# Splitting the weights in place, and a new order for the lead-in of a fused attention, conv-gate and MLP kernel

## The chip, the cores and the metric

The kernel runs on one core of a Trainium2 chip. The metric is the device time of one execution in microseconds (us); three executions are known of the kernel before, and one more under the profiler.

The engines, as the profile names them: PE is TensorE's matrix multiplication, PEld its weight loads, DVE is VectorE, ACT is ScalarE, POOL is GpSimd and SP is SyncE, which here only starts transfers. Each engine works through its own list of instructions in order and waits on semaphores for the others.

## What is computed

Four sequences of 768 tokens, eight heads of 48 channels. All of it is float32.

```python
# 1: gated linear attention, a recurrence over the tokens of each head
state = alpha[:, :, t, :, None] * state + einsum('bhd,bhe->bhde', k[:, :, t], v[:, :, t])
y[:, :, t] = einsum('bhd,bhde->bhe', q[:, :, t], state)
x = y as (batch, tokens, 384)
# 2: a gated layer, 384 -> 1024 -> 384
h = maximum(x @ w_in, 0)
conv = three taps over neighbouring tokens, per channel (conv_w)
x = (h * sigmoid(conv)) @ w_out
# 3: layer norm and MLP with a residual, 384 -> 1536 -> 384
xn = (x - mean(x)) / sqrt(var(x) + 1e-6) * g_ln
out = x + maximum(xn @ w_ch1, 0) @ w_ch2
```

## The kernel before

**Precision.** A float32 product in the MLP is made from rounded halves (type fp32r): each operand is held as hi, the rounded value, and lo, what is left of it, and three matmuls hi x hi, hi x lo, lo x hi are added. So each of the four weights is held twice in SBUF, as name_hi and name_lo.

**Weights.** They come in 22 pieces: six of w_in (128 x 512), four of w_out, six of w_ch1 and six of w_ch2 (128 x 768 each, for w_ch1 three blocks of 256 columns). For a piece, ScalarE starts the transfer into one of ten staging buffers ("stage", line 510); ScalarE copies it rounded to name_hi ("piece", lines 528 and 532); GpSimd subtracts hi from the staged values and writes name_lo ("piece", lines 479 and 484). The staging buffers lie in memory that the MLP uses later (scratch, the x2 and g buffers, cv), so a stage waits for the subtraction that last read its buffer, and several MLP steps of the first window wait for subtractions.

**The norm's folding.** Layer norm's mean and gain are folded into w_ch1: ScalarE multiplies the staged tile's three blocks by g_ln ("gain", line 518, three instructions), TensorE takes the mean over the 384 rows with a matrix of 1/384 (even) into one PSUM bank ("mean", line 988, three float32 matmuls, each two instructions), VectorE subtracts that mean from the whole tile in one instruction (centre, line 620), and only then the tile is split.

**Attention in chunks.** The 4 x 768 tokens are 24 chunks of 128. For one chunk there are the steps "a" (alpha turned on TensorE for the first six chunks, line 798, then the running product on VectorE, line 665, and the products at the chunk's end, line 672), "inv" (the reciprocal of the products in four quarters, line 685), "qk" (q and k turned, lines 813 and 814, and scaled, lines 692 and 694; for later chunks transposes on VectorE, lines 697 to 707), "sc" (scores on TensorE, line 830; copied by ScalarE, line 547; masked by GpSimd, line 491), "kt" (scaled keys turned, line 842, copied, line 551), "out" (outputs, lines 866 and 856), "upd" (the state's update, line 886), "state" (VectorE, lines 634 to 641) and "x" (the output split into xt_hi, line 555, and xt_lo, line 715).

**Stages.** The lead-in (lead_in) runs chunks 0 to 3 and most of the weights' work. "keep" steps in it are filler matmuls of the identity (line 995) whose result is not used: 60 of them, two instructions each. Eight windows of 384 tokens follow (window). The first half of a window is the gated layer: for each of eight tiles of 128 channels hid (line 905 to 907), ScalarE's relu and middle tap (lines 565 and 573), two taps on VectorE (line 724), the sigmoid (line 577), the product and its split (lines 731, 740, 742) and proj (lines 926 to 931). "cx" splits its result into x2_hi and x2_lo (lines 585 and 746). The second half is the MLP: twelve tiles z (lines 946 to 952), their split (lines 596 and 764), and proj2 (lines 975 to 980), each of nine matmuls; then "res" adds the rows (line 770), and ScalarE starts the stores. Three later chunks are laid among these steps by a table (beside in window). A second table (with_pieces) puts the remaining weight pieces into the first window.

**What sets the order.** Every engine walks the same plan, a list of (step, number) written out by the two functions, and picks the steps it has a part in. The plan's order is thus the order of every engine's list; there is no other planner. SyncE's list of loads (load_decays, load_keys, load_values, move_rows) is written out separately. Chunks 0 to 3 alternate between two sets of PSUM banks and two buffers of alpha and of the scaled keys; v, q and k have one buffer each, and a load waits until the chunk before has been turned (q, k) or used (v).

## Time and profile before

| | us |
|---|---|
| median of three executions | 652.45 |
| lowest and highest | 650.73 and 653.33 |
| profiled execution | 652.63 |
| its span | 650.7 |
| TensorE busy in the span | 634.3 (97%) |
| VectorE busy | 521.8 (80%) |
| ScalarE busy | 235.4 (36%) |
| GpSimd busy | 84.8 (13%) |

The span runs from the first to the last instruction of the profiled execution. The windows' first hid matmuls start at 50.7, 135.5, 211.2, 285.9, 361.7, 435.7, 511.4 and 582.1 us. Matmuls overlap and their ends are modelled, so a full PE column means that TensorE always had work, not that it was at its peak. A share of a whole span mixes stages; the readings below are made stage by stage.

### The profile page before, as it was taken

What the parts mean: (1) busy time and instruction counts of PE and PEld (TensorE: products, weight loads), DVE (VectorE), ACT (ScalarE), POOL (GpSimd) and SP (SyncE); (2) the same over time, 40 slices, a digit from 0 to 9 for tenths busy, and PEclk for the clock granted to TensorE, in tenths of its full rate; (3) what the DMA queues carried; (4) which work ended last, traced back from release to release, by engine and by line L of the source; (5) the groups of instructions that cost most, each with busy time, mean ns of one, the idle gap of its engine ahead of it and who ended that gap; (6) DMA issues with size and microseconds to landing.
All of it is one profiled execution on the core that took longest, in us unless ns stands there. A gap on an engine that the chain in (4) does not pass through costs nothing.

```text
span 650.7 us, 12896 instructions
## 1 busy us (share of the span) xinstructions
PE 634.3 (97%) x5141; PEld 606.9 (93%) x5141; DVE 521.8 (80%) x952; ACT 235.4 (36%) x470; POOL 84.8 (13%) x109
## 2 busy tenths in 40 slices
PE   6999989999999999999999999999999999999998
PEld 5898879999999999999999999999999999999897
DVE  6888986889988899789988899879997889239513
ACT  2576442244322542234322443215422343215310
POOL 1567231200001000010001000110000100010001
PEclk9999989999999999999999999999999999999999
DMA  8952214720253212630144202630135201110020
GB/s 190 267 129 61 84 43 85 157 86 1 50 129 87 66 38 32 164 99 1 40 105 102 85 9 52 149 105 18 39 64 143 86 2 22 28 37 1 5 33 36
DMA packets 123237, 47.65 MB, mean 73 GB/s; under 512 B 86799, under 2 KB 122410, under 8 KB 123178
## 3 DMA queue, kind: packets, MB, share of 16 engines
q1 hardware_dynamic: 113696, 34.23, 23.9%
q10 hardware_dynamic: 9482, 12.60, 5.8%
q8 instruction: 40, 0.66, 0.4%
q14 instruction: 19, 0.16, 0.1%
HBM read 37.37 MB, written 4.72 MB: 65 GB/s over the span
## 4 chain that ended last, share of the span: by engine, by line
PE 72%; DVE 19%; issue 3%; ACT 3%; SPq 2%; DMA 1%; ACTq 0%; DVEq 0%; POOL 0%; POOLq 0%
PE bank L946 8%; PE bank L947 7%; PE bank L952 7%; PE bank L976 7%; PE bank L980 6%; DVE cv L724 6%; PE bank L975 6%; PE bank L830 3%; PE bank L856 3%; PE bank L926 3%; DVE cv L731 3%; PE bank L931 3%; PE bank L927 3%; DVE g_lo L742 2%; PE bank L866 2%
## 5 line engine op out<-in xcount | busy, mean ns | idle before, releaser
L596 ACT ACTIVATE g_hi<-bank 128x384 fp32r<-128x384 f32 x96 | 47.5, 495 | 179.9 <-PE bank L952 179.9
L946 PE MATMUL bank<-x_hi,w_ch_hi 128*128 128x384 f32 x288 | 100.4, 349 | 0.6 <-ACT x_hi L585 0.6
L724 DVE SCALAR_TENSOR_TENSOR cv<-h,small_t,cv 128x384 f32<-128x384 f32 x128 | 83.0, 652 | 21.2 <-ACT cv L573 14.2
L947 PE MATMUL bank<-x_hi,w_ch_lo 128*128 128x384 f32 x288 | 97.0, 337 | 0.0
L764 DVE SCALAR_TENSOR_TENSOR g_lo<-bank,g_hi 128x384 fp32r<-128x384 f32 x96 | 52.1, 544 | 49.4 <-ACT g_hi L596 49.3
L976 PE MATMUL bank<-w_ch_lo,g_hi 128*128 128x384 f32 x264 | 88.9, 337 | 0.0
L975 PE MATMUL bank<-w_ch_hi,g_hi 128*128 128x384 f32 x264 | 88.2, 334 | 0.0
L491 POOL TENSOR_SCALAR_AFFINE_SELECT sc<-sc 128x512 f32<-128x512 f32 x48 | 31.4, 677 | 396.9 <-ACT sc L547 396.9
L685 DVE RECIPROCAL k_main<-decay 128x128 f32<-128x128 f32 x88 | 75.2, 909 | 3.3 <-PE bank L830 1.7
L926 PE MATMUL bank<-g_hi,w_out_hi 128*128 128x384 f32 x192 | 66.6, 347 | 4.5 <-DVE g_hi L740 4.1
L952 PE MATMUL bank<-x_lo,w_ch_hi 128*128 128x384 f32 x288 | 66.0, 337 | 0.0
L905 PE MATMUL bank<-xt_hi,w_in_hi 128*128 128x386 f32 x192 | 65.5, 341 | 0.2 <-DVE xt_lo L715 0.2
L907 PE MATMUL bank<-xt_hi,w_in_lo 128*128 128x386 f32 x192 | 65.2, 340 | 0.0
L906 PE MATMUL bank<-xt_lo,w_in_hi 128*128 128x386 f32 x192 | 65.1, 339 | 0.0
L927 PE MATMUL bank<-g_hi,w_out_lo 128*128 128x384 f32 x192 | 64.6, 336 | 0.0
L980 PE MATMUL bank<-w_ch_hi,g_lo 128*128 128x384 f32 x264 | 60.0, 335 | 0.0
L565 ACT ACTIVATE h<-bank 128x385 f32<-128x385 f32 x64 | 31.1, 486 | 78.2 <-PE bank L907 39.9
L946 PEld LDWEIGHTS bank<-x_hi,w_ch_hi 128*128 128x128 f32 x288 | 54.0, 188 | 3.2 <-ACT x_hi L585 0.9
L947 PEld LDWEIGHTS bank<-x_hi,w_ch_lo 128*128 128x128 f32 x288 | 54.2, 188 | 0.0
L952 PEld LDWEIGHTS bank<-x_lo,w_ch_hi 128*128 128x128 f32 x288 | 51.5, 188 | 0.1
L975 PEld LDWEIGHTS bank<-w_ch_hi,g_hi 128*128 128x128 f32 x264 | 49.6, 188 | 0.0
L976 PEld LDWEIGHTS bank<-w_ch_lo,g_hi 128*128 128x128 f32 x264 | 49.6, 188 | 0.0
(121 smaller groups left out, 1154.8 us busy)
## 6 DMA issues: line engine op xcount, KB each, us to landing
a_in<-in_alpha_dram SPq DMA_DIRECT2D x72, 96.0 KB, 2.3
q_in<-in_q_dram SPq DMA_DIRECT2D x72, 96.0 KB, 2.5
k_in<-in_k_dram SPq DMA_DIRECT2D x72, 96.0 KB, 2.6
v_in<-in_v_dram SPq DMA_DIRECT2D x24, 192.0 KB, 3.1
scratch<-scratch SPq DMA_DIRECT2D x128, 36.0 KB, 2.0
out_dram<-scratch ACTq DMA_DIRECT2D x24, 192.0 KB, 2.6
scratch<-in_moe_w_ch_dram ACTq DMA_DIRECT2D x9, 384.0 KB, 3.8
k_in<-in_k_dram SPq DMA_DIRECT2D x6, 192.0 KB, 4.6
```

Source lines behind the costliest of these rows:

```text
L685: nc.vector.reciprocal(k_hat(u)[:, cols], decay[u % 2][:, cols]).then_inc(inv_done, 1)
L724: nc.vector.scalar_tensor_tensor(out=cv[:, n % LAG, :], in0=h[:, tiles1(g, n) % NH, w + tap:w + tap + W], scalar=taps[:, tap, n:n + 1], in ...
L905: pe.matmul(dst, hi[:, wcols], xt_hi[:, c, o:o + WH], start=c == 0, stop=False)
L907: ins = pe.matmul(dst, lo[:, wcols], xt_hi[:, c, o:o + WH], start=False, stop=c == CT - 1)
L926: pe.matmul(ps_acc[c][:, 0:W], hi[:, wcols], g_hi[:, f % LAG, :], start=f == 0, stop=False)
L927: pe.matmul(ps_acc[c][:, 0:W], lo[:, wcols], g_hi[:, f % LAG, :], start=False, stop=False)
L946: pe.matmul(dst, hi[:, wcols], x2_hi[:, c, :], start=c == 0, stop=False)
L947: pe.matmul(dst, lo[:, wcols], x2_hi[:, c, :], start=False, stop=False)
L952: ins = pe.matmul(dst, hi[:, wcols], x2_lo[:, c, :], start=False, stop=c == CT - 1)
L975: pe.matmul(ps_acc[j][:, 0:C], part, hi[:, wcols], start=f == 0, stop=False)
L976: pe.matmul(ps_acc[j][:, 0:C], part, lo[:, wcols], start=False, stop=False)
L980: ins = pe.matmul(ps_acc[j][:, 0:C], part, hi[:, wcols], start=False, stop=False)
```

## The change

- **Split in place.** The staging buffers are gone. The memory of the four name_lo tensors is first named "loaded" (raw): a piece is loaded there, rounded into name_hi, and GpSimd writes the remainder over the raw values. The transfers have one semaphore a piece and wait for no buffer. GpSimd's subtractions have one common semaphore, counted in their order.
- **Gain in the centring.** ScalarE's scalings are gone. TensorE takes the mean with g_ln/384 (shares, made by one small VectorE instruction) as the stationary operand; VectorE does raw * gain - mean in three instructions of 128 x 256, one a block. The mean has two banks in the lead-in and bank 0 in the first window.
- **Second buffers.** v, q and k have a second buffer for the odd chunks of the lead-in (in scratch), and SyncE's loads are in a new order.
- **Lead-in.** A new order written out stage by stage, with 28 fillers instead of 60; half of chunk 3's reciprocals stand ahead of chunk 1's state; the last transfers are started at the lead-in's end. Three of the six w_ch1 tiles are centred there, three in the first window beside hid 5, 6 and 7.
- **First window.** Chunk 4's reciprocals, q and k, scores and outputs, and all of chunks 5 and 6, stand later, among the w_ch tiles; so do the splits of the w_ch1 and w_ch2 pieces.

```diff
@@ lead_in
+        plan = [("keep", 4), ("a", 0)] + inverses(0, 0, 1, 2, 3) + [("qk", 0), ("small", 0), ("a", 1), ("keep", 8)]
+
+        plan += [("sc", 0), ("kt", 0)] + inverses(1, 0, 1, 2, 3) + [("qk", 1)]
+        plan += several("piece", IN[0:2]) + [("stage", CH1[0])] + several("stage", OUT[0:2])
+        plan += [("a", 2), ("keep", 6), ("out", 0), ("upd", 0), ("state", 0), ("x", 0)]
+        plan += several("piece", IN[2:5]) + several("stage", OUT[2:4]) + [("keep", 8)]
+
+        plan += [("sc", 1), ("kt", 1)] + inverses(2, 0, 1, 2, 3) + [("qk", 2)]
+        plan += [("piece", IN[5]), ("piece", OUT[0])] + several("stage", CH1[1:3]) + [("stage", CH2[0])]
+        plan += [("a", 3), ("keep", 2), ("out", 1)] + inverses(3, 0, 1) + [("upd", 1), ("state", 1), ("x", 1)]
+
+        plan += [("sc", 2), ("kt", 2), ("mean", CH1[0])] + inverses(3, 2, 3) + [("qk", 3), ("border", 0)]
+        plan += several("piece", OUT[1:3]) + several("stage", CH1[3:5])
+        plan += [("out", 2), ("upd", 2), ("centre", CH1[0]), ("state", 2), ("x", 2)]
+
+        plan += [("sc", 3), ("kt", 3), ("a", 4), ("mean", CH1[1]), ("centre", CH1[1]), ("piece", OUT[3]), ("piece", CH2[0])]
+        plan += [("out", 3), ("upd", 3), ("x", 3), ("mean", CH1[2]), ("centre", CH1[2]), ("state", 3), ("piece", CH1[0])]
+        plan += [("stage", CH1[5])] + several("stage", CH2[1:6])
         return plan
@@ with_pieces
+        beside = {("hid", 5): [("mean", CH1[3]), ("centre", CH1[3])],
+                  ("hid", 6): [("mean", CH1[4]), ("centre", CH1[4])],
+                  ("hid", 7): [("mean", CH1[5]), ("centre", CH1[5])],
+                  ("proj", 7): [("piece", CH1[1])],
+                  ("cx", CT - 1): [("piece", CH1[2]), ("piece", CH2[1])],
+                  ("z", 1): [("piece", CH1[3])],
+                  ("z", 2): [("piece", CH2[2])],
+                  ("z", 4): [("piece", CH1[4])],
+                  ("z", 5): [("piece", CH2[3])],
+                  ("z", 6): [("piece", CH1[5])],
+                  ("z", 7): [("piece", CH2[4])],
                   ("z", 9): [("piece", CH2[5])]}
@@ window
+        if g == 0:
+            beside = {("gate", 2): inverses(A)[:1], ("gate", 3): inverses(A)[1:2],
+                      ("cx", CT - 1): inverses(A)[2:],
+                      ("z", 0): [("qk", A)],
+                      ("proj2", 0): [("sc", A), ("kt", A)],
+                      ("z", 3): [("a", Bc)],
+                      ("proj2", 1): [("out", A), ("upd", A), ("state", A), ("x", A)] + inverses(Bc),
+                      ("z", 5): [("qk", Bc)],
+                      ("proj2", 3): [("a", Cc)],
+                      ("proj2", 4): [("sc", Bc), ("kt", Bc)] + inverses(Cc),
+                      ("proj2", 5): [("out", Bc), ("upd", Bc), ("state", Bc), ("x", Bc)],
+                      ("z", 9): [("qk", Cc)],
+                      ("proj2", 7): [("a", An)],
+                      ("proj2", 8): [("sc", Cc), ("kt", Cc)] + inverses(An),
+                      ("proj2", 10): [("out", Cc), ("upd", Cc), ("state", Cc), ("x", Cc)],
+                      ("proj2", 11): [("qk", An)]}
@@ buffers
+        with nc.sbuf_tensor("loaded", [P, sum(cols for name, cols in WEIGHTS)], F32) as loaded:
+            pass
...
+            wts[name] = [None, sb(name + "_lo", [P, cols], F32R)]
+            raw[name] = loaded[:, taken:taken + cols]
...
+        k_alt = scratch[:, 0:HB]
+        v_alt = scratch[:, HB:2 * HB].rearrange("p (h e) -> p h e", e=HP)
+        q_early = [q_in, scratch[:, 2 * HB:3 * HB]]
+        k_early = [k_in, scratch[:, 3 * HB:4 * HB]]
@@ centre (VectorE)
-                means = ps_mean[:, 0:CW].unsqueeze(1).broadcast_to([P, CT, CW])
-                nc.vector.tensor_tensor(held, held, means, ALU.subtract).then_inc(centred, 1)
+                for c in range(CT):
+                    held = raw[name][:, c * F2 + first:c * F2 + first + CW]
+                    nc.vector.scalar_tensor_tensor(out=held, in0=held, scalar=gain[:, c:c + 1], in1=ps_mean(t)[:, 0:CW],
+                                                   op0=ALU.mult, op1=ALU.subtract).then_inc(centred, 1)
@@ mean (TensorE)
+                pe.wait_ge(s_stage[n], 16)
+                if t == 0:
+                    pe.wait_ge(shares_done, 1)
+                elif t == 2:
+                    pe.wait_ge(centred, CT)
+                elif t == BEFORE_MLP:
+                    pe.wait_ge(decay_done, AHEAD + 2)
+                elif t > BEFORE_MLP:
+                    pe.wait_ge(centred, CT * t)
@@ loads (SyncE)
+            load_keys(1)
+            load_decays(2)
+            load_values(1)
+            load_keys(2)
+            load_decays(3)
+            load_keys(3)
+            load_decays(4)
+            load_values(2)
+            load_keys(4)
+            load_values(3)
+            load_decays(5)
+            load_values(4)
+            load_keys(5)
@@ constants (GpSimd)
-            for held, unused in ((a_early[0], 1.0), (a_early[1], 1.0), (k_in, 0.0), (q_in, 0.0)):
+            for held, unused in ((a_early[0], 1.0), (a_early[1], 1.0), (k_early[0], 0.0), (q_early[0], 0.0),
+                                 (k_early[1], 0.0), (q_early[1], 0.0)):
...
-            nc.gpsimd.memset(even[:, :], 1.0 / C).then_inc(s_const, 1)
@@ first transfers (ScalarE)
+            act.wait_ge(q_loaded[0], 16)
+            for n in IN[3:6]:
+                stage_piece(n)
```

## Rows read from the trace of the kernel before

**Rows 1.** Windows view, core 0: stretch, length, busy us (instructions) by engine, PEclk, DMA, GB/s
```profile
0.00:50.70 50.70, 44.49 (x549) 39.85 (x550) 40.29 (x76) 25.03 (x48) 24.24 (x35) 1.00 0.77 192
50.70:86.60 35.90, 31.52 (x184) 29.08 (x188) 31.74 (x49) 19.59 (x34) 16.82 (x10) 0.99 0.24 67
86.60:135.50 48.90, 48.90 (x438) 46.54 (x438) 38.06 (x69) 14.42 (x29) 9.71 (x11) 0.97 0.43 95
135.50:162.50 27.00, 26.94 (x164) 26.30 (x163) 23.34 (x45) 13.82 (x27) 0.59 (x1) 1.00 0.13 42
162.50:211.20 48.70, 48.70 (x476) 46.47 (x474) 43.28 (x77) 12.71 (x27) 5.00 (x9) 1.00 0.39 88
...
88.00:89.00 1.00, 1.00 (x28) 0.93 (x24) 1.00 (x3) 0.64 (x1) 0.28 (x1) 0.50 0.00 0
```

**Rows 2.** Chain of waits: start us, us, what; third and fourth chunk, two later pieces
```profile
28.47 1.98 PE bank L995 x16
30.45 1.09 PE bank L830 x16
31.54 0.58 PE bank L842 x4
33.00 1.30 PE bank L988 x6
...
36.08 0.79 PE bank L866 x24
36.87 0.87 PE bank L856 x32
37.74 0.60 PE bank L886 x16
...
88.06 1.69 PE bank L856 x32
...
112.84 0.52 PE bank L980 x3
```

**Rows 3.** Timeline of the lead-in, VectorE: start us, us, engine, line, operation
```profile
20.40 3.38 DVE L685 RECIPROCAL k_main<-decay 128x128 f32<-128x128 f32 x4
...
25.26 1.36 DVE L665 TENSOR_TENSOR_SCAN decay<-bank,ident 128x128 f32<-128x128 f32 x4
...
29.11 1.61 DVE L638 TENSOR_TENSOR state<-state,ends 128x384 f32<-128x384 f32 x1
...
44.63 0.95 DVE L620 TENSOR_TENSOR early<-early,bank 128x768 f32<-128x768 f32 x1 [0.46 <-PE bank L988]
```

**Rows 4.** Timeline, hid and proj halves of the first and the second window
```profile
83.36 1.86 POOL L484 TENSOR_TENSOR w_ch_lo<-scratch,w_ch_hi 128x768 fp32r<-128x768 f32 x1 [2.51 <-ACT w_ch_hi L532]
...
83.56 2.07 DVE L742 TENSOR_TENSOR g_lo<-cv,g_hi 128x384 fp32r<-128x384 f32 x1
...
142.52 0.44 PE L926 MATMUL bank<-g_hi,w_out_hi 128*128 128x384 f32 x1
...
151.11 1.33 DVE L724 SCALAR_TENSOR_TENSOR cv<-h,small_t,cv 128x384 f32<-128x384 f32 x2
```

**Rows 5.** Timeline, end of the first window, VectorE and ScalarE
```profile
128.86 0.55 DVE L756 BATCH_NORM_STATS2 stats<-scratch 128x6 f32<-128x384 f32 x1
...
131.99 1.09 DVE L697 STREAM_TRANSPOSE q_hat<-q_in 128x512 f32<-128x512 f32 x1
...
135.70 1.66 DVE L770 SCALAR_TENSOR_TENSOR scratch<-bank,rstd,scratch 128x384 f32<-128x384 f32 x3
...
137.83 0.49 ACT L565 ACTIVATE h<-bank 128x385 f32<-128x385 f32 x1 [6.35 <-DVE scratch L770]
```

**Rows 6.** Timeline, TensorE, with the idle time before a piece and its releaser
```profile
15.83 0.63 PE L798 MATMUL bank<-ident,a_in 128*128 128x128 f32 x4 [1.63 <-ACT k_row L551]
...
83.58 0.45 PE L926 MATMUL bank<-g_hi,w_out_hi 128*128 128x384 f32 x1 [1.47 <-DVE g_hi L740]
...
609.76 0.44 PE L946 MATMUL bank<-x_hi,w_ch_hi 128*128 128x384 f32 x1 [0.58 <-ACT x_hi L585]
```

More of the change, by code:

```diff
@@ L58, in gated_attention_conv_mlp_kernel @@
             by_name[name].append((name, t, t * n, per * n, view[:, t:t + per, :]))
-    SLOTS = ("S0", "S1", "S2", "S3", "X0", "X1", "X2", "G0", "G1", "C0")
-    order = [("w_in", "G0"), ("w_in", "G1"), ("w_in", "C0"), ("w_in", "S0"), ("w_in", "S1"), ("w_in", "S2"),
[3 rows of a table removed]
-    taken = {name: iter(by_name[name]) for name in by_name}
-    pieces = [next(taken[name]) for name, slot in order]
-    slot_of = [slot for name, slot in order]
-    turn_of = [slot_of[:i + 1].count(slot_of[i]) for i in range(len(order))]
+    pieces = [piece for name in ("w_in", "w_out", "w_ch1", "w_ch2") for piece in by_name[name]]
     NPIECE = len(pieces)
-    assert NPIECE == sum(len(v) for v in by_name.values())
     number = {(name, t, first): i for i, (name, t, first, m, src) in enumerate(pieces)}
     IN, OUT, CH1, CH2 = range(0, 6), range(6, 10), range(10, 16), range(16, 22)
+    BEFORE_MLP = 3
     AHEAD = 3
@@ L78, in lead_in @@
     def lead_in():
-        plan = [("keep", 4), ("a", 0)] + [("inv", (0, i)) for i in range(NI)] + [("qk", 0), ("small", 0), ("a", 1), ("keep", 8)]
-        beside = {0: [("stage", n) for n in IN[3:6]] + [("piece", IN[0]), ("piece", IN[1])],
-                  1: [("stage", OUT[0]), ("stage", OUT[1]), ("piece", IN[3]), ("piece", IN[4])],
-                  2: [("border", 0), ("mean", CH1[0]), ("stage", CH1[4]), ("stage", CH1[5]), ("stage", OUT[3]),
-                      ("piece", OUT[0]), ("piece", OUT[1])],
-                  3: [("mean", CH1[2]), ("piece", CH1[0]), ("piece", CH1[1])]}
@@ L86, in lead_in @@
-        behind = {0: [("piece", IN[2])] + [("stage", n) for n in CH1[0:3]],
-                  1: [("piece", IN[5]), ("gain", CH1[0]), ("gain", CH1[1]), ("stage", CH1[3]), ("stage", OUT[2])],
-                  2: [("mean", CH1[1]), ("gain", CH1[2]), ("gain", CH1[3]), ("piece", OUT[2]), ("gain", CH1[4]), ("gain", CH1[5])],
-                  3: [("mean", CH1[3]), ("piece", OUT[3]), ("piece", CH1[2])]}
-        for u in range(AHEAD + 1):
-            plan += [("sc", u), ("kt", u)] + [("inv", (u + 1, i)) for i in range(NI)]
-            if u < AHEAD:
-                plan.append(("qk", u + 1))
-            plan += beside[u]
-            if u + 2 <= AHEAD + 1:
-                plan.append(("a", u + 2))
-            plan += [("keep", 6), ("out", u), ("upd", u), ("state", u), ("x", u)] + behind[u]
-            if u < AHEAD:
-                plan.append(("keep", 8))
@@ L192, in gated_attention_conv_mlp_kernel @@
         gain = small_t[:, TAPS * FT1:NSM]
+        shares = sb("shares", [P, CT])
         HELD = NP * M * D
@@ L261, in a_slot, with loads, values, ps_mean @@
             return n % 2 if n <= AHEAD else 0
+        def loads(n):
+            return [a_slot(u) for u in range(n + 1)].count(a_slot(n))
+        def values(n):
+            return v_alt if a_slot(n) else v_in
+        def ps_mean(t):
+            return bank[6 + t % 2] if t < BEFORE_MLP else bank[0]
         def k_hat(n):
@@ L291, in gated_attention_conv_mlp_kernel @@
         q_scaled = sem("q_scaled")
-        v_loaded = sem("v_loaded")
+        v_loaded = [sem(f"v_loaded{i}") for i in range(2)]
         a_turned = sem("a_turned")
@@ L506, in stage_piece @@
                 name, t, first, m, src = pieces[n]
[L507 to L519 removed]
+                held = raw[name].rearrange("p (t n) -> p t n", t=CT)[:, :, first:first + CW] if name == "w_ch1" else (
+                    raw[name][:, first:first + m].rearrange("p (t n) -> p t n", t=src.shape[1]))
@@ L539, in run @@
                         stage_piece(n)
-                    elif what == "gain":
-                        scale_piece(n)
                     elif what == "piece":
@@ L644, in run @@
                 for what, n in plan:
-                    if what == "mean":
+                    if what == "centre":
                         centre(n)
@@ L789, in a @@
                     return
-                pe.wait_ge(a_loaded[a_slot(n)], 16 * ([a_slot(u) for u in range(n + 1)].count(a_slot(n))))
+                pe.wait_ge(a_loaded[a_slot(n)], 16 * loads(n))
                 before = same_banks_before(n)
```

153 lines of the change are left out of this document (55 added, 98 removed), and 3 rows, old and new, of the table order.

## The prediction

> **What bounds the kernel now.** I read the table of windows first, because it separates the stages [rows 1]. In the lead-in (0 to 50.7 us) TensorE is busy 44.5 us of 50.7 and VectorE 40.3. The first window's hid and proj half (50.7 to 86.6) takes 35.9 us, the same half of the second window 27.0. The z and proj2 halves take 48.9 and 48.7, with TensorE busy throughout. From the second window on nothing is left to win for this change, since TensorE is busy 26.9 of 27.0 and 48.7 of 48.7 us: the change can act on the first 135.5 us only.
>
> The chain of waits says what the lead-in is made of [rows 2]: one chunk costs TensorE 1.09 (scores) + 0.58 (keys turned) + 0.79 + 0.87 (outputs) + 0.60 (update) us; a mean of a w_ch1 tile costs 1.30; eight filler matmuls (16 records) cost 1.98 us, 0.2475 each, and they stand in the chain, so they are on the path. VectorE's own list [rows 3] gives the reciprocals (3.38 a chunk), the scan (1.36, with 0.2 for the ends behind it 1.55) and the subtraction of means (0.95 a tile of 768 elements; q_hat and k_hat have 512, so I estimate 0.63 each, 1.25 a chunk). Its state product took 1.61 us at 29.11 beside a GpSimd subtraction, against 0.56 without one.
>
> **Lead-in.** Removed: 60 fillers become 28, 32 x 0.2475 = 7.9 us of TensorE, all on the path. ScalarE loses 18 scalings with gain; they were beside other work, so I price them at nothing. The transposes of chunk 4's q and k leave for the first window (eight, at about the 0.6 for four of the keys: I take 0.9, as they run back to back). Added: three memsets for the second buffers, less the one of even, ahead of ident on GpSimd, at some 0.14 us each 0.3 us at the very start, where TensorE waits for ident; one small VectorE product (shares), hidden. The centring becomes three scalar_tensor_tensors of 128x256 in place of one 128x768. No row has that shape; the 128x768 at 0.95 bounds it from below, three times half of line 724's pair of 128x384 (1.33, [rows 4]), 2.0, from above. I take 0.4 each, 1.2 a tile, near the first, since it reads means from PSUM as that row does.
>
> I lay the new order out from the end of the second chunk's update: at 28.47 before [rows 2], 1.0 earlier for two fillers instead of six, 0.3 later for the start, so 27.8. TensorE then has, without a filler: scores and keys of chunk 2 (1.7), a mean (1.3), q and k of 3 (0.9), out and update (2.3), scores and keys of 3 (1.7), a of 4 (0.6), a mean (1.3), out and update (2.3), a mean (1.3): 13.4, to 41.2. VectorE from 20.7 (20.40 and the 0.3): inv 2 3.4, qk 1.25, a 1.55, inv 3 3.4, state 1.1, x 0.5, qk 1.25, centre 1.2, state 1.1, x 0.5, a 1.55, centre 1.2, x 0.5: 18.5, to 39.2, plus some 0.3 of waits for transposes. Two state products may be stretched by GpSimd by 1.05 each and the small products by 0.5. So the two engines end within 1 us, and the first hid starts at 42.0 (bounds 41.2, TensorE alone; 45, every stretch and a late transfer). Gain 50.7 - 42.0 = 8.7. The transfers: SP now sends k, q and v of chunk 1 without a wait and w_in's last three pieces go out at about 6 us; in its new order SP waits for the turned k and q before v, which is not late. ScalarE's in-order list holds x of chunk 1 behind the piece w_out 0, loaded at about 17 us and needed at 25; I take it as there, and a late one costs what is missing up to 3 us.
>
> **First window, hid and proj.** The undisturbed form is the second window's 27.0, less keys and scores of its chunk (1.7): 25.3. Three means add 3.9. Start: in the second window proj 0 starts 7.0 after hid 0 [rows 4]; here the table load and six transfers issued on ScalarE just ahead of h put g_hi later: 7.8 against 6.3 of hid work, so 1.5 to 1.8 of waiting; I take 1.8. New wait: the mean of w_ch1 4 waits for the centring of 3 (one bank). VectorE ends the taps of f=5 at 152.4, 9.9 after proj 0 started [rows 4]; TensorE ends hid 5 6.35 after it. Two quarters of chunk 4's reciprocal (1.7) and the centring (1.2) make VectorE 6.4 late after hid 5, while TensorE asks for the mean after 1.3 + 1.55 + 1.6 = 4.45: a wait of 2.0. Behind it stand proj 3 and all of TensorE. Gone: GpSimd's seven subtractions beside the taps. In the old trace the one at 83.36 stretched g_lo to 2.07 us from some 0.56 [rows 4]; three taps were stretched likewise. One comes back: the piece after proj 7 lies beside the last g_lo, 0.5. Sum 25.3 + 3.9 + 1.8 + 2.0 + 0.5 = 33.5 against 35.9: gain 2.4.
>
> **First window, z and proj2.** The outputs of chunk 4 no longer lie between proj 7 and z 0. The last window has no chunk there either, and TensorE waited 0.58 us for x_hi [rows 6]; with x_lo I take 0.75. A z or proj2 step is nine matmuls, three take 0.52 us [rows 2], so 1.57. 24 steps 37.7; chunk 4 whole (qk 0.9, scores and keys 1.7, out and update 2.3), a of 5 0.6, qk of 5 0.9, scores and out of 5 2.8, chunk 6 3.2: 50.1. Before it was 48.9 with 1.7 of half clock, so this half grows by 2.0 with the wait at x_hi. GpSimd's nine pieces lie beside operations that read PSUM or are reciprocals, which the trace shows unstretched (0.95 for the mean subtraction, 3.38); price nothing, upper bound 1.5 (one g_lo's stretch) each on VectorE, of which most has slack.
>
> The tail is the new bound. The last chunk of the window is moved from proj2 7 to proj2 10 and chunk 7's q and k from z 11 to proj2 11. Counted from z 0: TensorE ends z 9 after 17 steps of 1.57 and 9.2 of chunk work, at 35.9; its relu and g_lo take 1.0, and only then, at 36.9, may VectorE start q and k of chunk 6, which take 3.7 (131.99 to 135.70, [rows 5]); then a of 7 (1.10 + 1.37 + 0.17), a g_lo 0.5, three statistics (0.88 each), reciprocals 3.4, g_lo of z 11: 50.3. TensorE is at proj2 11 at 50.1 - 1.57 = 48.5: a wait of 1.8. VectorE goes on with state, x, q and k of 7 (4.8) and the three residual rows (1.66), to 56.8; ScalarE, whose list has the stores ahead of h, starts h 0 at 57.3, 5.4 after hid 0 instead of 2.35 (135.48 to 137.83). hid 2 waits for it, and proj 0 of window 2 comes 3.1 late. Lost: 1.8 + 3.1 = 4.9.
>
> **Sum.** Start of hid 0: -8.7. First half -2.4. Second half: +0.75 + 50.1 + 1.8 - 48.9 = +3.75. Late h 0: +3.1. Together -4.25. Half clock: the new waits (2.0 in front of a mean, 2.7 behind hid 1) are longer than the 1.47 and 0.79 that stood ahead of the old stretch at 86.4 (the 1.47 in [rows 6]); one such stretch costs 1.7 (3.4 us at 0.5, one us of it in [rows 1]), and in the lead-in a wait of 1.63 had none behind it [rows 6]. I count 0.15 of one, +0.25, since the waits that I have on paper may each turn out shorter: -4.0. The profiled execution took 652.63 with a span of 650.7 and 1.9 around it; it lies 0.2 over the median of the three runs. So 652.45 - 4.0 = 648.4.
>
> **The rivals.** (a) VectorE is not late at the tail: the q and k of chunk 6 start without z 9, or GpSimd's end of contention gives VectorE the 4.9 back. Then -4.25 - 4.9 = -9.15: 643.3. For it speaks VectorE's load in that half, about 44 of 52 us; against it, the written order. (b) The lead-in doesn't shorten as laid out: transfers crowd (the DMA engines were at 0.77 over the whole lead-in, [rows 1], and more is asked of them sooner), ScalarE stands at w_out 0 and GpSimd's masks stand behind three pieces; 3 us of the 8.7 go: 651.4. (c) The other side: the clock. Without fillers TensorE's short chunk operations are all there is between waits in the lead-in. If its clock falls to 1.2 GHz from 27.8 on, the 13.4 us of work become 13.4 x 1.69/0.87 = 26 by the same group of matmuls at half clock in the old trace (line 856, 1.69 at 88.06 against 0.87, [rows 2]), of which VectorE's waits hide little: hid 0 at 52 instead of 42, so -4.25 + 10 = +5.75: 658; with the fall in only one chunk of the two (+6), +1.75: 654. It decides from 8 us of work at half clock on. Against it: my layout has TensorE busy nearly throughout.
> The Trainium skill, page "TensorE: Matmul & The Clock Gate", Part 1, says that the throttled clock is the default and that activity releases it, which is the argument for the fillers that this change takes away. By that rule case (c) is what follows as soon as my layout is wrong on how densely TensorE is fed; by the row at 15.83 [rows 6], where 1.63 us of waiting left the clock at its higher level, nothing follows.
>
> **Numbers.** Forecast 0.47 (645.5 to 650), (a) 0.18, (b) 0.22, (c) 0.13. The range that leaves out 2 in 10 is 643 to 654, taking in both bounds of the centring (-1.5 to +4.8 us of VectorE's time over six tiles against the 1.2 taken) and of the start (41.2 to 45). Under 0.5% (3.3 us) a measurement tells nothing from no change. Faster by more (below 649.2): all of (a) and most of the forecast, 0.56; slower (above 655.7): 0.09 from (c); the rest, 0.35, within.
>
> **What would show it.** Right: hid 0 at 41 to 43 us; no filler in the chain behind 27 us; a wait of TensorE at the second mean of the window; a wait for g_lo at its last proj2; residual rows starting 4 to 5 us after hid 0 of window 2, and h 0 behind them. Wrong: a clock under 1.0 in 25 to 42 us, hid 0 later than 45, ScalarE or TensorE waiting for a transfer there, windows from the third on unlike those before.

## The result, and the profile after

The changed kernel took 648.05 us (median of 8 runs, 647.41 to 650.28) against 650.84 us for the kernel before (8 runs beside it, 650.29 to 653.63). The ratio is 0.9948 with a 95% interval of 0.9933 to 0.9963: about half a per cent faster. The profiled execution took 650.28 us with a span of 648.5; that of before took 652.63 with 650.7.

One thing is needed to read these times. Both kernels have stretches of 3.4 us at half clock (1.2 GHz) in some executions and not in others, and each costs 1 to 2 us. Of the 8 runs of the changed kernel, the four with a mean granted clock of 1.0 took 647.41 to 647.71, the three at 0.997 648.38 to 648.75, and the profiled one, at 0.994, 650.28. Runs of the kernel before at 0.999 or 1.0 mostly took 650.2 to 651.9. So at full clock the change is worth about 3.3 us, and the profiled execution of after carries two half-clock stretches (9.7 to 13.2 and 136.0 to 139.4) against one of before.

The table of windows of the changed kernel, core 0, split where [rows 1] split that of before; the columns are the same (stretch, length, busy time by engine with instructions, PEclk, DMA share, GB/s):

```profile
0.00:42.80 42.80, 35.75 (x471) 31.19 (x471) 35.77 (x73) 17.02 (x29) 23.29 (x37) 0.96 0.90 230
42.80:76.00 33.20, 29.75 (x162) 28.35 (x162) 29.42 (x56) 14.56 (x26) 3.78 (x2) 1.00 0.20 68
76.00:77.60 1.60, 0.93 (x6) 0.61 (x5) 0.61 (x2) 1.13 (x4) 0.00 (x0) 1.00 0.00 0
77.60:130.50 52.90, 50.43 (x468) 47.47 (x467) 39.49 (x72) 19.38 (x36) 21.68 (x18) 1.00 0.37 82
130.50:157.50 27.00, 24.86 (x133) 24.49 (x132) 23.21 (x44) 12.37 (x24) 0.00 (x0) 0.94 0.19 54
157.50:209.90 52.40, 52.40 (x507) 49.78 (x506) 46.32 (x82) 14.33 (x30) 5.66 (x9) 1.00 0.34 80
```

The lead-in is 7.9 us shorter (42.8 against 50.7). Hid and proj of the first window end at 76.4: 33.6 us against 35.9. The rest of that window, to hid 0 of the second at 130.5, takes 54.1 against 48.9. The second window takes 79.4 against 75.7. Together -7.9 - 2.3 + 5.2 + 3.7 = -1.3. The third window then is 0.6 shorter than before, where TensorE waited 0.7 us for k_main and now does not; the later ones together are 0.3 shorter, which I did not take apart.

TensorE's waits in the first window and at the start of the second, changed kernel, from 42 to 140 us (for whom TensorE waited, by line; us in total, times, longest):

```profile
PE bank L918 <- ACT h L582: 2.1, 1, 2.1
PE bank L1008 <- DVE loaded L631: 1.7, 1, 1.7
PE bank L939 <- DVE g_hi L748: 1.7, 2, 0.9
PE bank L869 <- POOL sc L523: 1.2, 1, 1.2
PE bank L838 <- DVE k_main L720: 1.1, 1, 1.1
PE bank L959 <- ACT x_hi L596: 0.7, 1, 0.7
PE bank L981 <- DVE g_lo L772: 0.2, 1, 0.2
```

Line 918 is hid, 1008 a mean of a w_ch1 tile, 939 proj, 869 outputs and 838 scores of a chunk, 959 z, 981 the last proj2. These waits come to 8.7 us. The whole timeline of the same execution shows where each falls and what made VectorE or GpSimd late (start, us, engine, line, operation, and in brackets the idle time before it with its releaser):

```profile
26.63 1.81 POOL L516 TENSOR_TENSOR w_out_lo<-loaded,w_out_hi 128x768 fp32r<-128x768 f32 x1
27.19 1.28 DVE L685 TENSOR_TENSOR ends<-decay,own 128x8 f32<-128x8 f32 x1
32.35 0.30 PE L821 MATMUL bank<-ident,scratch 128*128 128x128 f32 x1 [1.26 <-DVE xt_lo L728]
34.74 1.25 DVE L631 SCALAR_TENSOR_TENSOR loaded<-loaded,small_t,bank 128x256 f32<-128x256 f32 x3
39.31 1.74 DVE L685 TENSOR_TENSOR ends<-decay,own 128x8 f32<-128x8 f32 x1
...
63.09 1.53 PE L1008 MATMUL bank<-loaded,shares 128*128 128x256 f32 x6 [1.75 <-DVE loaded L631]
68.79 0.36 DVE L748 CAST g_hi<-cv 128x384 fp32r<-128x384 f32 x1
72.36 1.96 POOL L511 TENSOR_TENSOR w_ch_lo<-loaded,w_ch_hi 128x768 fp32r<-128x768 f32 x1 [27.75 <-ACT w_ch_hi L549]
72.67 1.87 DVE L748 CAST g_hi<-cv 128x384 fp32r<-128x384 f32 x1
74.60 0.44 PE L939 MATMUL bank<-g_hi,w_out_hi 128*128 128x384 f32 x1 [0.83 <-DVE g_hi L748]
...
114.89 1.84 POOL L516 TENSOR_TENSOR w_ch_lo<-loaded,w_ch_hi 128x768 fp32r<-128x768 f32 x1 [6.30 <-ACT w_ch_hi L553]
115.71 1.57 DVE L712 TENSOR_TENSOR q_hat<-q_hat,decay 128x512 f32<-128x512 f32 x1
119.31 1.16 PE L838 MATMUL bank<-q_hat,k_main 64*128 64x128 f32 x16 [1.08 <-DVE k_main L720]
125.04 0.55 POOL L528 TENSOR_TENSOR rstd<-rstd,half 128x1 f32<-128x1 f32 x1 [0.32 <-DVE rstd L769]
125.55 1.23 POOL L523 TENSOR_SCALAR_AFFINE_SELECT sc<-sc 128x512 f32<-128x512 f32 x2
126.92 1.08 PE L869 MATMUL bank<-sc,v_in 128*32 128x128 f32 x32 [1.17 <-POOL sc L523]
133.30 1.66 DVE L778 SCALAR_TENSOR_TENSOR scratch<-bank,rstd,scratch 128x384 f32<-128x384 f32 x3
135.44 0.49 ACT L582 ACTIVATE h<-bank 128x385 f32<-128x385 f32 x1 [6.89 <-DVE scratch L778]
135.99 0.67 PE L918 MATMUL bank<-xt_hi,w_in_hi 128*128 128x386 f32 x1 [2.14 <-ACT h L582]
```

Three things are to be seen. First, from 26 us on the lead-in has one wait of TensorE left that the timeline names, for VectorE at 32.35: TensorE and VectorE run nearly level there, as laid out. Ahead of 26 us TensorE waits 2.00 us for the decays of chunk 1, until 9.45, and the first half-clock stretch lies right behind that. This wait differs between the profiled executions of both orders (old order: none in before, 1.4 in experiment 5; new order: 2.00 here, 0.9 in experiment 9, none in experiment 1), so it is not put down to the change. Second, operations of VectorE are stretched where a GpSimd subtraction lies beside them: the 128x8 product takes 1.28 and 1.74 us instead of its usual 0.17, the cast 1.87 instead of 0.36, q_hat 1.57 instead of 0.69. Third, the end of the first window: VectorE works without a pause (the residual rows start at 133.30, 2.8 us after hid 0), h 0 follows at 135.44, and hid 2 waits 2.14 us for it. In [rows 5] the residual rows start 0.2 us after hid 0 of that window and h 0 comes in time.

### The profile page after: what moved, and what is told of

It is laid out like the page before. It is cut to its first block, busy times and chain, and to the rows that moved or that the text cites. A ratio compares the mean times of both kernels' runs of the same rounds, so it can differ in the third digit from the quotient of the medians.

```text
span 648.5 us, 12754 instructions
## 1 busy us (share of the span) xinstructions
PE 627.7 (97%) x5077; PEld 600.4 (93%) x5077; DVE 519.2 (80%) x965; ACT 228.6 (35%) x452; POOL 82.6 (13%) x111
## 4 chain that ended last, share of the span: by engine, by line
PE 78%; DVE 15%; issue 3%; ACT 2%; DMA 1%; SPq 0%; ACTq 0%; DVEq 0%
PE bank L959 8%; PE bank L965 8%; PE bank L960 8%; PE bank L993 7%; PE bank L989 7%; PE bank L988 7%; DVE cv L737 4%; PE bank L939 4%; PE bank L838 4%; PE bank L944 4%; PE bank L940 3%; PE bank L869 3%; PE bank L918 3%; PE bank L920 3%; PE bank L919 3%
## 5 line engine op out<-in xcount | busy, mean ns | idle before, releaser
L772 DVE SCALAR_TENSOR_TENSOR g_lo<-bank,g_hi 128x384 fp32r<-128x384 f32 x96 | 52.0, 542 | 54.1 <-ACT g_hi L604 53.5
L737 DVE SCALAR_TENSOR_TENSOR cv<-h,small_t,cv 128x384 f32<-128x384 f32 x128 | 78.2, 615 | 21.0 <-ACT cv L588 14.0
L960 PEld LDWEIGHTS bank<-x_hi,w_ch_lo 128*128 128x128 f32 x288 | 54.1, 188 | 0.0
```

What stands on the lines that cost most here:

```text
L737: nc.vector.scalar_tensor_tensor(out=cv[:, n % LAG, :], in0=h[:, tiles1(g, n) % NH, w + tap:w + tap + W], scalar=taps[:, tap, n:n + 1], in ...
L960: pe.matmul(dst, lo[:, wcols], x2_hi[:, c, :], start=False, stop=False)
```

## The experiments

All times are medians, each beside runs of the kernel before on the same chip. "After" is the changed kernel, whose own median is 648.05.

**1. The tail earlier.** After, with the last chunk's pieces one or two places earlier in the first window:

```
-  ("z", 9): [("qk", Cc)],
-  ("proj2", 7): [("a", An)],
-  ("proj2", 8): [("sc", Cc), ("kt", Cc)] + inverses(An),
-  ("proj2", 10): [("out", Cc), ("upd", Cc), ("state", Cc), ("x", Cc)],
-  ("proj2", 11): [("qk", An)]}
+  ("z", 8): [("qk", Cc)],
+  ("proj2", 6): [("a", An)],
+  ("proj2", 7): [("sc", Cc), ("kt", Cc)] + inverses(An),
+  ("proj2", 8): [("out", Cc), ("upd", Cc), ("state", Cc), ("x", Cc)],
+  ("z", 11): [("qk", An)]}
```

> The changed kernel with the last chunk's steps of the first window one to two places earlier (q and k of chunk 6 at z 8, its scores at proj2 7, its outputs at proj2 8, q and k of chunk 7 at z 11). Theory A, the gain was given back by VectorE's lateness at the first window's tail: the waits there (1.08 for k_main, 1.17 for the masks, 0.22 for g_lo, and 2.14 for h behind hid 1 of the next window) shrink to about 1 us together, so 3 to 4 us less: 644 to 645.5, and no stretch at half clock behind hid 1. Rival B, that half is bound by TensorE's own work and GpSimd's pieces, whatever the order: within 1 us of the changed kernel, 647 to 649. Rival C, q and k of chunk 6 come too late from memory for z 8: VectorE waits for the transfer and the time does not change.

Measured: 645.96 against 651.87, ratio 0.9902 [0.9882, 0.9922]. TensorE's waits in the same stretch of this kernel:

```profile
PE bank L918 <- ACT h L582: 1.2, 1, 1.2
PE bank L981 <- DVE g_lo L772: 0.8, 1, 0.8
...
PE bank L838 <- DVE k_main L720: 0.2, 1, 0.2
```

The wait for GpSimd's masks is gone, that for k_main is 0.2 instead of 1.1, that for h 1.2 instead of 2.1. Window 1 takes 86.3 us and window 2 77.5, without the half-clock stretch behind hid 1. The placement of the last chunk was worth 2.1 us, less than the 3 to 4 expected: the tail is where part of the gain was given back.

**2. The fillers back.** After, with the 32 fillers put back in their places:

```
- plan += [("a", 3), ("keep", 2), ("out", 1)] + inverses(3, 0, 1) + [("upd", 1), ("state", 1), ("x", 1)]
+ plan += [("a", 3), ("keep", 6), ("out", 1)] + inverses(3, 0, 1) + [("upd", 1), ("state", 1), ("x", 1), ("keep", 8)]
- plan += [("out", 2), ("upd", 2), ("centre", CH1[0]), ("state", 2), ("x", 2)]
+ plan += [("keep", 6), ("out", 2), ("upd", 2), ("centre", CH1[0]), ("state", 2), ("x", 2), ("keep", 8)]
- plan += [("sc", 3), ("kt", 3), ("a", 4), ("mean", CH1[1]), ("centre", CH1[1]), ("piece", OUT[3]), ("piece", CH2[0])]
+ plan += [("sc", 3), ("kt", 3), ("a", 4), ("keep", 6), ("mean", CH1[1]), ("centre", CH1[1]), ("piece", OUT[3]), ("piece", CH2[0])]
```

> The changed kernel with its lead-in's fillers back to 60 at the places of before. Theory A, the 32 fillers left TensorE's path: TensorE had one wait of 1.26 us in the stretch, so of 7.9 us about 6.5 come back: hid 0 at 49 to 49.5 instead of 42.8, and 654 to 655. Rival B, the lead-in is bound by VectorE and the fillers lie in waits: hid 0 under 45 and under 650.5. If the clock of the stretch was the matter, the granted clock would be higher than in the changed kernel's lead-in and the loss smaller.

Measured: 655.23, ratio 1.0050 [1.0035, 1.0065], so 7.2 us above after. Hid 0 starts at 48.0 instead of 42.8, a little less late than the 49 to 49.5 expected. In the new order the fillers stand in the path, and keeping them costs more than the whole change gives. Eleven of the 12 runs have a mean clock of 0.997 or less (in the profiled one the stretch lies at 142.0 to 145.4), so the fillers did not save the clock where it falls.

**3. The kernel before with 28 fillers.** The same removal, alone, in the old order:

```
- plan += [("keep", 6), ("out", u), ("upd", u), ("state", u), ("x", u)] + behind[u]
- if u < AHEAD:
+ plan += [("keep", (6, 2, 0, 0)[u]), ("out", u), ("upd", u), ("state", u), ("x", u)] + behind[u]
+ if u < 1:
      plan.append(("keep", 8))
```

> The kernel before with only its fillers cut from 60 to 28, at the changed kernel's places; buffers, splitting, centring and order as before. Theory A, the fillers are the whole gain of the lead-in: VectorE waited 5.0 us between 20 and 51 us, which it would lose, so hid 0 at 45.5 to 46.5 instead of 50.7, the rest as before, and 646 to 647, thus under the changed kernel's 648. Rival B, without the second buffers and the new order the work behind the fillers is not ready (loads, ScalarE's scalings): hid 0 at 48.5 or later and 649 or more. Rival C, TensorE's clock falls between 28 and 50 us: granted clock under 0.9 there and no gain.

Measured: 652.31 against 651.87, ratio 1.0006 [0.9987, 1.0024]: nothing. Hid 0 starts at 50.8, as before. Where the fillers stood there are waits now. Timeline of this kernel, TensorE and ScalarE, with one piece of its chain of waits and one row of its table of windows:

```profile
24.37 7.27 DMA q_in<-in_q_dram
...
31.73 0.30 PE L813 MATMUL bank<-ident,q_in 128*128 128x128 f32 x1 [2.49 <-DMA q_in<-in_q_dram]
32.63 2.29 PE L988 MATMUL bank<-early,even 128*128 128x256 f32 x6
34.00:35.00 1.00, 1.00 (x5) 0.71 (x4) 0.75 (x3) 0.00 (x0) 1.00 (x2) 0.50 1.09 344
...
41.41 2.49 ACT L518 ACTIVATE scratch<-scratch,small_t 128x256 f32<-128x256 f32 x6
43.80 1.05 ACT L547 ACTIVATE sc<-bank 128x512 f32<-128x512 f32 x2
...
44.95 0.86 PE L866 MATMUL bank<-q_hat,state 128*32 128x128 f32 x24 [2.07 <-issue]
...
50.79 0.42 PE L905 MATMUL bank<-xt_hi,w_in_hi 128*128 128x386 f32 x1 [1.02 <-DVE xt_lo L715]
```

TensorE waits 2.49 us for the q of the fourth chunk, whose load took 7.27 us in the chain of waits, and 2.07 us where the scores' copies on ScalarE stand behind six scalings with gain. Between the two its clock is at half from 33.1 to 36.5 us, which costs 1.7 (the mean at 32.63 took 2.29 us), and ScalarE's scalings follow that work. So below the old fillers lay the late load, ScalarE's list and a fall of the clock. The last is not only in this execution: nine of the 12 runs have a mean clock of 0.995 or less, against three of the 23 runs of before beside them.

**4. Short subtractions, after.** The split's remainders on GpSimd cut to 48 columns, and TensorE reads hi in place of lo. The kernel leaves the weights' remainders out of its result; the number of matmuls is the same:

```
- nc.gpsimd.tensor_tensor(lo[:, first:first + m], raw[name][:, first:first + m],
+ nc.gpsimd.tensor_tensor(lo[:, first:first + 48], raw[name][:, first:first + 48],
- hi, lo = wts["w_in"]
+ hi = lo = wts["w_in"][0]
...
```

> The changed kernel with GpSimd's subtractions cut to 48 of 512 or 768 columns, and TensorE reading the hi weights in place of the lo weights, so the weights' remainders are left out of the result; the number of matmuls is the same. Theory A, GpSimd beside VectorE costs the changed kernel what its stretched rows show: 1.1 and 1.6 on the chunk-end products, 0.4 on a state product in the lead-in, 1.5 on a g_hi, 0.9 on q_hat in the first window: hid 0 about 2 us earlier, the rest of the window about 2 us shorter, 644 to 645. Rival B, these lie in slack: under 1 us, 647 to 648.

Measured: 645.59, ratio 0.9899 [0.9877, 0.9922], between the two forecasts. Hid 0 at 40.2, window 1 85.8 us:

```profile
40.20:126.00 85.80, 80.89 (x633) 76.52 (x632) 67.16 (x129) 35.09 (x64) 8.28 (x19) 1.00 0.30 78
```

TensorE's wait for k_main falls from 1.1 to 0.2 us, and that at the last proj goes; the 1.2 for the masks stays, so it is not owed to the subtractions.

**5. Short subtractions, before.** The same edit in the kernel before:

```
- nc.gpsimd.tensor_tensor(lo[:, first:first + m], held,
+ nc.gpsimd.tensor_tensor(lo[:, first:first + 48], held[:, 0:48],
...
```

> The kernel before with GpSimd's subtractions cut to 48 of 512 or 768 columns and TensorE reading hi weights in place of lo, so the weights' remainders are left out of the result; the matmul count is the same. The changed kernel lost 2.5 us by the same cut. Theory A, GpSimd beside VectorE cost the kernel before more, above all in the first window's hid and proj half, whose stretched rows add up to some 6 us of VectorE of which TensorE saw the waits of 2.9 and 0.8 us and one stretch at half clock behind them: 4 to 6 us less than before, 645.5 to 647.5, so half and more of what the change gained there is the moved subtractions. Rival B, most of it lay in slack there too: 2 us or less, 649 and more.

Measured: 645.99 against 651.86, ratio 0.9915 [0.9893, 0.9937]. The table of windows of this kernel:

```profile
0.00:50.30 50.30, 43.94 (x549) 39.63 (x550) 37.95 (x76) 25.02 (x48) 10.57 (x36) 1.00 0.77 193
50.30:129.00 78.70, 78.01 (x620) 74.73 (x619) 64.08 (x117) 34.20 (x63) 9.79 (x18) 1.00 0.38 90
```

The first window takes 78.7 us against the 84.8 of before, with TensorE busy 78.0 of them; 1.7 of that difference is the half clock. So GpSimd's subtractions cost the kernel before 5.9 us by the medians, nearly all of it in the first window; they cost after 2.5 (648.05 to 645.59). The cut takes away both the stretching of VectorE and GpSimd's own time, and the two were not told apart. Without the subtractions the two kernels are within 0.4 us of each other by the medians: hid 0 comes 10.1 us sooner in after (40.2 against 50.3), and its first window is 7.1 us longer (85.8 against 78.7), its second 2.7 longer (78.4 against 75.7).

**6. Loads that wait as with one buffer.** After, with q, k and v of each chunk waiting for the one before to be turned or used; the new order of SyncE's list stays:

```
- if n >= 2: sp.wait_ge(qk_turned, same_banks_before(n) + 1)
+ if n >= 1: sp.wait_ge(qk_turned, n)
- earlier = same_banks_before(n)
+ earlier = n - 1
```

> The changed kernel with its loads of q, k and v in the lead-in made to wait as if each had one buffer (for the chunk just before to be turned or used). Theory A, in the kernel before without fillers TensorE waited 2.5 us for q of chunk 3, which landed 7.3 us after its issue; with the new order, without a filler behind chunk 1, the same wait appears here: hid 0 at 45 to 46.5 instead of 42.3 to 42.8 and 650.5 to 652. So fillers and second buffers pay only together. Rival B, the new order of the loads alone is enough: hid 0 within 0.7 us of the changed kernel and 647.5 to 649.

Measured: 656.51 against 651.86, ratio 1.0067 [1.0054, 1.0080], far above the 650.5 to 652 expected. Hid 0 at 50.3. A piece of this kernel's chain of waits and a row of its timeline:

```profile
21.27 9.57 DMA h<-in_alpha_dram
27.12 0.45 PE L821 MATMUL bank<-ident,q_in 128*128 128x128 f32 x1 [5.12 <-issue]
```

TensorE waits 5.1 us in one piece at 22 to 27 us and 1.8 for the decays of chunk 3, whose load took 9.57 us, and the profiled execution runs at half clock for 10.2 us (26.5 to 36.8). So the 8.5 us over after are the waits and what the clock lost by them; all six runs have a mean clock of 0.989 or 0.992.

**7. ScalarE's scalings back.** After, with 18 scalings of 128x256 whose result nobody reads, 6 behind the second chunk's x and 12 behind the third's:

```
+ plan += [("gain", 0), ("gain", 1)]
...
+ plan += [("gain", i) for i in range(2, 6)]
...
+ for c in range(CT):
+     to = (x2_hi, x2_lo, g_hi, g_lo)[(n * CT + c) // 4 % 4].rearrange("p c w -> p (c w)")
+     nc.scalar.activation(to[:, (n * CT + c) % 4 * CW:((n * CT + c) % 4 + 1) * CW] if n * CT + c < 16 else spare_out[:, (n * CT + c - 16) * CW:(n * CT + c - 15) * CW], dummy[:, :], ACT.Copy, scale=gain[:, c:c + 1])
```

> The changed kernel with 18 more scalings of 128x256 on ScalarE (their results are not used), six behind chunk 1's x and twelve behind chunk 2's x, where the kernel before had them. Theory A, they are not free once the fillers are gone: the twelve take 5 us of ScalarE just ahead of the copies of chunk 3's scores, and in the kernel before without fillers TensorE stood 2.07 us for these copies: hid 0 1.5 to 3.5 us later and 649.5 to 651.5. Rival B, ScalarE has room: hid 0 within 0.7 us and 647.5 to 648.7.

Measured: 650.99 against 651.86, ratio 0.9991 [0.9982, 1.0001], 2.9 above after. Timeline of this kernel, ScalarE and TensorE:

```profile
36.28 1.69 ACT L569 ACTIVATE g_lo<-spare_cols,small_t 128x256 fp32r<-128x256 f32 x4
37.87 0.89 ACT L569 ACTIVATE spare_out<-spare_cols,small_t 128x256 f32<-128x256 f32 x2
38.67 1.06 ACT L575 ACTIVATE sc<-bank 128x512 f32<-128x512 f32 x2
39.83 0.86 PE L890 MATMUL bank<-q_hat,state 128*32 128x128 f32 x24 [2.39 <-issue]
```

The scores' copies stand behind the scalings, and TensorE waits 2.39 us for them. All 12 runs have a mean clock of 0.995 or 0.997, and the profiled one has its stretch at half clock at 136.9 to 140.3, behind hid 1. Its 650.82 lie 3.3 over the runs of after at full clock; the stretch explains some 1.7, which leaves some 1.6 for the scalings in the lead-in.

**8. The reciprocals of chunk 4 out of the first half.**

```
- beside = {("gate", 2): inverses(A)[:1], ("gate", 3): inverses(A)[1:2],
-           ("cx", CT - 1): inverses(A)[2:],
+ beside = {("cx", CT - 1): inverses(A),
```

> The changed kernel with only the two quarters of chunk 4's reciprocals moved from behind gate 2 and gate 3 to behind cx. Theory A, TensorE's wait of 1.75 us at the second mean is exactly VectorE's 1.7 us of reciprocals ahead of it: the wait is under 0.3 us, nothing comes back in the second half, and the time is 1.0 to 1.8 us under the changed kernel's 648.05: 646.3 to 647. Rival B, the reciprocals, now behind cx, delay q and k and g_lo there and TensorE waits as long at z 1 or at the scores of chunk 4: 647.7 or more.

Measured: 648.22 against 651.22, ratio 0.9946 [0.9928, 0.9965]: no change to after, where 646.3 to 647 was expected. Timeline of TensorE in this kernel:

```profile
60.36 1.53 PE L1007 MATMUL bank<-loaded,shares 128*128 128x256 f32 x6 [0.21 <-DVE loaded L630]
...
79.62 0.41 PE L958 MATMUL bank<-x_hi,w_ch_hi 128*128 128x384 f32 x1 [0.90 <-DVE g_lo L771]
```

The wait at the second mean falls from 1.75 to 0.21, so its cause was the one that the forecast named. But the time does not fall, as rival B had it: 0.90 comes back two z steps into the next half, where VectorE still has the reciprocals. Five of its six runs have a mean clock of 0.997 (after: four of eight are below 1.0); the sixth, at 1.0, took 647.34 against after's 647.5.

**9. Experiments 1 and 8 together, and two pieces moved.** GpSimd's piece behind proj 7, beside the stretched cast, goes to cx, and one of cx to z 1:

```
- ("proj", 7): [("piece", CH1[1])],
- ("cx", CT - 1): [("piece", CH1[2]), ("piece", CH2[1])],
- ("z", 1): [("piece", CH1[3])],
+ ("cx", CT - 1): [("piece", CH1[1]), ("piece", CH1[2])],
+ ("z", 1): [("piece", CH2[1]), ("piece", CH1[3])],
```

> The changed kernel with the tail of the first window earlier as in e1, all four reciprocals of chunk 4 behind cx instead of two behind gate 2 and gate 3, and the split of the second w_ch1 tile behind cx instead of behind proj 7 (one w_ch2 split one step later for it). Theory A, TensorE's wait of 1.75 us at the second mean is VectorE's 1.7 us of reciprocals ahead of it, and its wait of 0.83 us at the last proj is the cast stretched to 1.87 us by GpSimd: both go, and it is 2.0 to 2.6 us under e1's 645.96: 643.3 to 644.0. Rival B, what leaves the first half is late in the second, where VectorE sets the tail: 645 to 646.

Measured: 644.25 (643.77 to 644.96) against 651.86, ratio 0.9882 [0.9867, 0.9898]: 3.8 better than after, the fastest of all, and just above the 643.3 to 644.0 of the forecast. The table of windows of this kernel:

```profile
0.00:41.70 41.70, 34.47 (x472) 29.84 (x472) 35.17 (x73) 17.02 (x29) 23.30 (x37) 1.00 0.94 237
41.70:126.50 84.80, 81.14 (x632) 76.29 (x632) 69.10 (x130) 34.98 (x64) 25.77 (x20) 1.00 0.30 78
126.50:203.90 77.40, 75.93 (x637) 72.70 (x636) 68.25 (x123) 26.54 (x54) 5.67 (x9) 1.00 0.29 72
```

TensorE's busy time in the first window is the same as in after (81.1); the 2.9 us that the window loses were all waiting. No half clock is left in these rows.

**10. One buffer and the old order of loads.** After, with the waits of experiment 6 and SyncE's list as it was before:

```
- load_keys(1)
  load_decays(2)
- load_values(1)
- load_keys(2)
- load_decays(3)
- load_keys(3)
...
+ load_keys(1)
+ for n in range(2, AHEAD + 2):
+     load_decays(n + 1)
+     load_keys(n)
+     load_values(n - 1)
```

> The changed kernel with its q, k and v loads waiting as with one buffer and in the order that SyncE had before; e6 had the same waits in the new order and lost 8.5 us, to 656.5. Theory A, the loads' late issue is what costs, since one issued beside the weights' transfers took 7 us to land: hid 0 2.5 to 5 us later than the changed kernel's 42.3 to 42.8, 650.5 to 653. Rival B, e6's loss was its order alone (v of chunk 1 ahead of k and q of chunk 2): hid 0 within 1 us and 648 to 649.

Measured: 655.11 against 651.22, ratio 1.0053 [1.0032, 1.0074]. Hid 0 at 47.7. TensorE waits for v, 5.1 us in two pieces; the longer one in the timeline of this kernel:

```profile
42.65 1.28 PE L874 MATMUL bank<-q_hat,state 128*32 128x128 f32 x24 [4.31 <-DMA scratch<-in_v_dram]
```

The forecast was 650.5 to 653. All four runs have a mean clock of 0.995, and the profiled one has two stretches at half clock (42.9 to 46.4 and 141.9 to 145.3); after with two stretches took 650.28, so some 5 of the 7 us are left when the clock is taken out. So the second buffers are worth 7 us in this order, 5 by the waits and the rest by the clock, and experiment 6's 8.5 was not owed to the new list alone.

## Why the prediction held, and where it missed

**The sum.** Forecast 648.4 and measured 648.05; in terms of the change, forecast -4.0 against -2.8 by the medians and -3.4 by the ratio (0.0052 of 650.84). By the profiled executions it is -2.35, with one half-clock stretch more in after than in before. That the time itself was met within 0.4 us is luck: the forecast counted from 652.45, the median of three runs of the kernel before, which by eight runs is 1.6 lower, and it took 1.2 too much off it.

**Lead-in, -8.7 forecast, -7.9 measured.** The start at 42.0 was to be seen at 41 to 43 and came at 42.8 with the wait of 2.00 and the half-clock stretch early in the lead-in. Experiments 8 and 9, which leave the lead-in alone, have hid 0 at 41.6 and 41.7; the execution of experiment 9 has 0.93 for that wait and no stretch. The centring took 1.25 us a tile for the 1.2 taken. The stretching beside GpSimd that I had put on two state products (1.05 each) fell mostly on the two 128x8 products (1.1 and 1.6); one state product took 0.95.

**The reasons given for it were wrong in three steps.** "32 x 0.2475 = 7.9 us of TensorE, all on the path" read the old chain as if whatever stood in it were work that could be taken away. Experiment 3 took the fillers alone away and hid 0 did not move. "ScalarE loses 18 scalings ... I price them at nothing" failed: experiment 7 puts them at 1.6 us in the lead-in and with the clock at 2.9. That the second buffers' loads were only "not late" hid their price, 7 to 8.5 us with what the clock loses by their absence (experiments 6 and 10). The gain of the lead-in is that of all three together: each of them, undone alone, takes half of it or more away, save the scalings, which take a fifth. The total came out because the new order was laid out piece by piece from [rows 2] and [rows 3], and did not rest on the subtraction of the fillers. No run undoes the split in place by itself, so what the transfers' free start adds is not shown.

**First half, 33.5 forecast, 33.6 measured.** The wait at the second mean, forecast 2.0, was 1.75, and experiment 8 shows its cause. The two waits for g_hi came to 1.7 (0.88 at proj 0 and 0.83 at the last), where I had 1.8 and 0.5 for the start and the last g_lo. So the waits were 3.5 for 4.3, and the work between them 30.1 for 29.2: that the half came out is in part two misses that cancel. The piece beside the end of proj stretched not g_lo but the cast ahead of it.

**Second half, +3.75 forecast, +5.2 measured.** The 0.75 at x_hi was 0.67. The step that failed is "price nothing" for GpSimd's nine pieces there: the piece at 114.89 stretched q_hat by 0.88 us (1.57 for 0.69), and TensorE waited 1.08 us for k_main right behind it (0.2 in experiment 4, without the subtraction). The tail's wait of 1.8 at the last proj2 was right in size and wrong in place: 0.22 at that proj2 and 1.17 ahead of the outputs, where the masks on GpSimd stand behind three small powers that wait for VectorE's statistics. I had looked through VectorE's list and not through GpSimd's. Waits in this half came to 2.47 behind z 0 against 1.8, and the work between them to 50.9 (53.4 from z 0 at 77.1, less 2.47) against 50.1; this 0.8 I did not take apart.

**Late h 0, +3.1 forecast, +3.7 measured.** The residual rows were to start 4 to 5 us after hid 0 and started 2.8 after it; the forecast's own sum gives 3.2 (50.3 + 4.8 against 50.1 + 1.8), so the sign was written down wrong and the sum was near. h 0 came 4.9 behind hid 0 (5.4 forecast), the wait was 2.14. The rest is the clock.

**Half clock, +0.25 forecast.** This term is mis-sized. "0.15 of one" stretch was a chance for waits that I had myself put at 2 us and more; four of the 8 runs show at least one. The row that I leant on, a wait of 1.63 without a fall [rows 6], says only that a fall is not certain. The three after-runs at 0.997 lie 1 us over those at 1.0 and the one at 0.994 2.8 over.

**The rivals.** (a), VectorE not late at the tail, fell: it is late, and experiments 1 and 9 show what that costs (2.1, and 3.8 with the rest). (b), loads and ScalarE's list holding up the lead-in, is not what happened in after; it is what happens as soon as either aid goes (experiments 6, 7 and 10), and it explains why experiment 3 gained nothing. (c), the clock for want of fillers: no half clock between 27 and 42.8 us in after. The stretch at 9.7 to 13.2 lies where the fillers are unchanged, and with all fillers back (experiment 2) the clock still fell behind hid 1. But what (c) describes does happen where the layout is not dense: in experiments 3, 6 and 10 the clock fell to half within the lead-in, at or behind waits of 2.49, 5.12 and 4.31 us. The Trainium skill, page "TensorE: Matmul & The Clock Gate", Part 1, has activity release the throttle. The profiled executions bear that out to this degree: each stretch behind hid 1 follows a wait of about 2.1 us, and in experiments 1 and 9, where that wait is 1.2, there is none. A wait of that length does not always bring one: experiment 4's execution waits 2.2 us behind hid 1 and experiment 7's 2.39 in the lead-in, both without a fall there.

**Where the rest of the gain went.** At full clock after gains about 3.3 us. Some 2.4 of it is what GpSimd's subtractions no longer cost (experiment 5's runs at full clock, 645.3 to 646.0, lie 5.0 under those of before; experiment 4's, 644.8 to 644.9, only 2.6 under those of after). That leaves about 1 for everything else, the new order included: its 10 us in the lead-in go back as the work moved into the first window and as waits there and in the second. Of those waits 3.3 us at full clock can be had back (644.2 for 647.5), as experiment 9 shows.

## What to carry to other kernels

A filler in the chain of waits is not a cost until it is known what would stand in its place: look up, for the work behind it, when its load landed and when its copies left the other engines' lists, or take it out alone and see whether the next stage starts sooner and whether the clock holds. When work is moved out of a lead-in into a window, lay out every in-order list at the place where it lands, the small one of GpSimd too, and place the last pieces early; here that alone took the gain at full clock from about 3.3 to 5.4 us (experiment 1). A subtraction of two SBUF operands on GpSimd should stand beside operations that read PSUM, or beside a reciprocal.

## What the runs showed of the hardware that I had not expected

- The smallest operation suffers as much as a large one beside a GpSimd subtraction: the 128x8 product took 1.28 and 1.74 us for 0.17, the cast of 128x384 from one SBUF tile 1.87 for 0.36, the 128x512 product 1.57 for 0.69. None of them ended before the subtraction beside it did: 28.47 for 28.44, 41.05 for 41.02, 74.54 for 74.32, 117.28 for 116.73 us. At the same time reciprocals (3.38 for four at 93.69, beside the subtraction at 95.22) and operations with one operand in PSUM kept their times. The Trainium skill, page "GPSIMD Engine Reference", section Specifications, says that GpSimd shares its SBUF interfaces with VectorE and that VectorE instructions in a 2-port mode or with two SBUF inputs contend with it; by that rule the products with both operands in SBUF suffer and those with one in PSUM do not, and the trace agrees. The cast has one SBUF input; whether it ran in a 2-port mode no row shows.
- The same program shows a stretch at half clock in one execution and not in the next, and kernels with the same wait of 2.1 us behind hid 1 differ in how often: three of eight runs of after at a clock of 0.997 and one at 0.994, five of six at 0.997 in experiment 8, twelve of twelve at 0.995 or 0.997 in experiment 7. What in the moment of the wait decides this stays open.
- A load of a chunk's tensor can take 7.3 to 9.6 us in the lead-in (7.27 for q in experiment 3, 9.57 for the decays in experiment 6), against a median of 2.3 to 2.8 us from issue to landing for most of the later chunks' loads in after. The second buffers do not shorten it: in after the loads of k and q into them take medians of 8.7 and 9.0 us, the longest of the chunks' loads, and TensorE waits for none of them. They may be issued earlier, so that their time lies beside other work. The row for q in the DMA view of after (KB each, median us to landing):

```profile
scratch<-in_q_dram SPq DMA_DIRECT2D x2, 192.0 KB, 9.0
```
